# First-layer token tiles of 256, 384, 384 and 512 tokens, with attention chunks taken two iterations sooner

**Trace summary.** How to read it: one execution, slowest core, us unless ns; L and a number is a source line. 1 busy time by engine, 2 the same in 40 slices (tenths; PEclk the granted TensorE clock), 3 DMA queues, 4 the chain that set the end, 5 groups by cost and what they waited for, 6 DMA issues and landing times.

```text
span 884.4 us, 13404 instructions
## 1 busy us (share of the span) xinstructions
PE 877.2 (99%) x5306; PEld 738.2 (83%) x5306; DVE 402.6 (46%) x710; ACT 284.8 (32%) x575; POOL 2.0 (0%) x11
## 2 busy tenths in 40 slices
PE   8999999999999999999999999999999999999998
PEld 8899988888888888888888888888888888888886
DVE  7987674444555444431242454343242343333232
ACT  3643232223223222322433434332322322322332
POOL 0000000000000000000000000000000000000000
PEclk9999999999999999999999999999999999999999
DMA  7966645323333431214411300200200200000000
GB/s 228 301 178 168 154 105 142 83 78 115 84 86 98 146 91 42 78 26 130 143 37 53 107 1 1 72 0 1 72 1 1 71 1 1 37 0 1 36 1 36
DMA packets 79438, 66.47 MB, mean 75 GB/s; under 512 B 46480, under 2 KB 65168, under 8 KB 79376
## 3 DMA queue, kind: packets, MB, share of 16 engines
q1 hardware_dynamic: 79376, 65.62, 25.2%
HBM read 46.20 MB, written 14.68 MB: 69 GB/s over the span
## 4 chain that ended last, share of the span: by engine, by line
PE 97%; DVE 1%; DMA 1%; issue 0%; SPq 0%; ACT 0%; DVEq 0%
PE acc_ps L463 45%; PE up_ps L445 15%; PE up_ps L446 15%; PE up_ps L447 15%; PE bank_a L376 3%; PE bank_t L410 1%; PE bank_t L403 1%; PE up_ps L410 1%; PE up_ps L426 1%; PE up_ps L473 1%; DMA att_in<-alpha 0%; DVE win_lo L715 0%; DVE kk L623 0%; DMA x_new<-y 0%; PE bank_b L376 0%
## 5 line engine op out<-in xcount | busy, mean ns | idle before, releaser
L463 PE MATMUL acc_ps<-g_hi,wout_hi 128*128 128x512 f32 (+1 forms) x624 | 235.2, 377 | 0.6 <-DVE wout_lo L715 0.5
L445 PE MATMUL up_ps<-x_hi,win_hi 128*128 128x512 f32 (+1 forms) x624 | 232.8, 373 | 0.7 <-DVE x_lo L687 0.7
L463 PE MATMUL acc_ps<-g_hi,wout_lo 128*128 128x512 f32 (+1 forms) x624 | 232.7, 373 | 0.0
L463 PE MATMUL acc_ps<-g_lo,wout_hi 128*128 128x512 f32 (+1 forms) x624 | 232.6, 373 | 0.0
L446 PE MATMUL up_ps<-x_lo,win_hi 128*128 128x512 f32 (+1 forms) x624 | 232.6, 373 | 0.0
L447 PE MATMUL up_ps<-x_hi,win_lo 128*128 128x512 f32 (+1 forms) x624 | 232.5, 373 | 0.0
L693 DVE TENSOR_TENSOR h<-h 128x512 f32<-128x512 f32 x96 | 66.4, 692 | 243.4 <-ACT h L547 243.4
L699 DVE TENSOR_TENSOR g_lo<-h,g_hi 128x512 fp32r<-128x512 f32 (+1 forms) x208 | 133.2, 642 | 89.8 <-ACT g_hi L542 89.7
L540 ACT ACTIVATE h<-up_ps 128x512 f32<-128x512 f32 (+1 forms) x112 | 60.1, 536 | 272.2 <-PE up_ps L447 266.8
L547 ACT ACTIVATE h<-up_ps 128x512 f32<-128x512 f32 x96 | 57.4, 598 | 262.9 <-PE up_ps L447 262.9
L463 PEld LDWEIGHTS acc_ps<-g_hi,wout_hi 128*128 128x128 f32 x624 | 117.4, 188 | 22.5 <-DVE wout_lo L715 1.0
(11 more groups left out here) (87 smaller groups left out, 485.6 us busy)
## 6 DMA issues: line engine op xcount, KB each, us to landing
att_in<-alpha SPq DMA_DIRECT2D x24, 258.5 KB, 3.3
att_in<-k SPq DMA_DIRECT2D x24, 256.0 KB, 4.2
att_in<-q SPq DMA_DIRECT2D x24, 256.0 KB, 4.3
stage<-w_in SPq DMA_DIRECT2D x16, 384.0 KB, 5.1
stage<-w_out SPq DMA_DIRECT2D x16, 384.0 KB, 3.3
turned_dram<-y SPq DMA_DIRECT2D x20, 256.0 KB, 4.3
kk_tok<-turned_dram SPq DMA_DIRECT2D x80, 64.0 KB, 2.8
att_in<-v SPq DMA_DIRECT2D x24, 192.0 KB, 2.9
```

The source lines that it names most:

```text
L445: pe.matmul(bank, win_hi[:, c, w], x_hi[:, c, cols], start=(c == 0), stop=False)
L463: last = pe.matmul(acc_ps[c][:, wide], a, b, start=(m == 0 and i == 0), stop=(m == MT - 1 and i == 2))
```

**Timings so far.**

| | before |
|---|---|
| time, median of 3 runs | 886.09 us (885.96 to 886.47) |
| profiled execution: time, span | 886.12 us, 884.4 us |
| granted TensorE clock | 1.00 |
| TensorE matmuls busy | 877.2 us, 99% of the span |
| VectorE busy | 402.6 us, 46% |
| ScalarE busy | 284.8 us, 32% |
| chain that ended last, by engine | PE 97%, DVE 1%, DMA 1% |
| TensorE's waits, over the whole span | 3.8 us in five waits, the last of them 37 us after the start |

**Computes.**

```python
for t in range(S):
    state = alpha[:, :, t, :, None] * state + einsum('bhd,bhe->bhde', k[:, :, t], v[:, :, t])
    y[:, :, t] = einsum('bhd,bhde->bhe', q[:, :, t], state)
x = y.transpose(0, 2, 1, 3).reshape(3072, 384)
h = x @ w1_in                       # 384 x 2048
x = (h * tanh(softplus(h))) @ w1_out
h = maximum(x @ w2_in, 0)
out = (h * h) @ w2_out
```

**Patch.** The first layer's tiles are 2, 3, 3, 4, 4, 4, 4 chunks, still seven tiles of 16 iterations and 24 chunks. In `chunk_at` the offset is 8 in place of 6, which puts every step of every chunk from chunk 3 on two iterations sooner; the input split comes at step 7 in place of 8, which makes it three iterations sooner. The loads of chunks 3, 4 and 5 stand further ahead in the queue of transfers. A tile of 384 tokens lies across two 512-wide blocks of the buffer between the layers, so its store can be two transfers, and the waits on them count accordingly.

```diff
-FIRST = (2, 2, 4, 4, 4, 4, 4)
+FIRST = (2, 3, 3, 4, 4, 4, 4)
...
-SCAN, SCALE, SCORES, VALUES, INPUT = -3, -2, 0, 4, 8
+SCAN, SCALE, SCORES, VALUES, INPUT = -3, -2, 0, 4, 7
...
 def chunk_at(it, step):
-    s, rest = divmod(it - step + 6, 4)
+    s, rest = divmod(it - step + 8, 4)
     return s if rest == 0 and EARLY <= s < CHUNKS else None
...
+        def stored(n):
+
+            return sum((START[t + 1] + 3) // 4 - START[t] // 4 for t in range(n)) * Q
...
             def store_mid(n):
                 sp.wait_ge(res_ready, (n + 1) * KD)
-                to, col = divmod(START[n] * P, TILE)
-                wide = FIRST[n] * P
-                sp.dma_start(mid[to, :, :, col:col + wide], res[:, :, 0:wide]).then_inc(mid_stored, Q)
+                for to in range(START[n] // 4, (START[n + 1] + 3) // 4):
+
+                    a, b = max(START[n], 4 * to), min(START[n + 1], 4 * to + 4)
+                    sp.dma_start(mid[to, :, :, (a - 4 * to) * P:(b - 4 * to) * P],
+                                 res[:, :, (a - START[n]) * P:(b - START[n]) * P]).then_inc(mid_stored, Q)
...
             move_y(1)
+            load_chunk(3)
             load_weights(0, 4)
             load_weights(0, 5)
+            load_values(3)
             load_weights(1, 0)
             load_weights(1, 1)
             move_y(2)
-            load_chunk(3)
-            load_values(3)
+            load_chunk(4)
             load_weights(0, 6)
             load_weights(1, 2)
             load_weights(0, 7)
             load_weights(1, 3)
-            load_chunk(4)
             load_values(4)
+            load_chunk(5)
             load_weights(1, 4)
             load_weights(1, 5)
-            load_chunk(5)
             load_weights(1, 6)
...
-                if s % 4 == 0 and s >= 8:
-                    store_mid(s // 4 - 2)
+                if s % 4 == 1 and s >= 9:
+                    store_mid((s - 9) // 4)
...
-                    wait(act, mid_stored, n * Q)
+                    wait(act, mid_stored, stored(n))
```

More of the change, by code:

```diff
@@ L335, in _ @@
             sp.wait_ge(inc_done, CHUNKS)
-            sp.wait_ge(mid_stored, 4 * Q)
+            sp.wait_ge(mid_stored, stored(3))
             load_mid(0)
@@ L342, in _ @@
             store_mid(N1 - 1)
-            sp.wait_ge(mid_stored, N1 * Q)
+            sp.wait_ge(mid_stored, stored(N1))
             for n in range(N2 - 1):
@@ L557, in read_acc @@
                 if n < N1:
-                    wait(act, mid_stored, n * Q)
+                    wait(act, mid_stored, stored(n))
                 else:
-                    act.wait_ge(mid_stored, N1 * Q)
+                    act.wait_ge(mid_stored, stored(N1))
                     wait(act, out_stored, (n - N1) * Q)
```

**After the run.** The edit cost 0.86% of the run time.

| | before | after |
|---|---|---|
| time, median | 886.09 us | 893.63 us |
| profiled execution: time, span | 886.12 us, 884.4 us | 893.63 us, 891.9 us |
| mean granted TensorE clock | 1.00 | 0.996 |
| first down projection starts | 29.31 us | 32.48 us |
| first up projection of tile 1 starts | 65.81 us | 73.09 us |

The changed kernel takes 1.0086 times as long, 95% interval 1.0075 to 1.0097: slower by 7.5 us, outside the predicted range of 885.8 to 889.6 us. Its five executions lie between 891.48 and 896.56 us, with mean granted clocks of 0.994 to 0.998, where those of before spread over half a microsecond.

The account below looks back on a forecast made before the run. From 24.67 us on TensorE was taken to set the time; 886.1 + 0.2 (tile 0) + 1.2 (start of tile 1) = 887.5 us, matmuls counted 0. Range 885.8 to 889.6 us; faster 0.07, same 0.53, slower 0.40.

Parts of the forecast that it names:

- Matmuls cost the same in sum: First layer's tiles: two 384-wide tiles cost what a 256- and a 512-wide one cost together, 0.173 us per 384-wide matmul; counted 0.
- Waits of TensorE in tile 0: Tile 0: first down projection held up about 1 us, old waits of about 1 us gone; net about +0.2 us.
- VectorE's order: Tile 0: chunk 3's scan, 1.22 us, comes ahead of the output weights' first split, delaying the first down projection about 1 us.
- way to slower: Through all of tile 0, VectorE and crowded transfers fall behind, some 2 us more than counted, giving 889.5 us; slower 0.40.
- The old waits in tile 0: Iterations 3 to 6: waits of about 1 us go, as the weight splits come with less between them.
- Start of tile 1: Chunk 4's input split in iteration 15: chain of about 2.2 us plus 0.2 against a 1.08 us down projection; stall about 1.2 us.

**Why the prediction was wrong.**

The change costs 7.5 us (886.1 to 893.6 us) because it asks for two things sooner than they can be fed, the first block of the output weights and the input of tile 1. In the profiled execution the first is the larger: chunk 3's loads were put ahead of that weight block in the queue, so TensorE's first down projection starts 3.2 us late (32.48 against 29.31 us), and 2.1 us more are lost behind it, at half clock and to a wait for chunk 4's turned keys. The second is a wait of 2.0 us at the start of tile 1. Together that is 7.3 us, by which tile 1 starts later (73.09 against 65.81 us); everything behind its start takes 818.8 us against 818.6 us. The runs show that mending one of the two does not do: with the first block of the output weights sent ahead of chunk 3's keys, queries and values the kernel still took 891.92 us, and with the tiles of before put back 889.61 us.

Step by step:

- Matmuls cost the same in sum: right. 384-wide iterations of 18 matmuls start 3.12 us apart, 0.173 us for each, as worked out from the 256- and 512-wide ones.
- Waits of TensorE in tile 0, put at about +0.2 us net: this is the step that failed. They came to 5.3 us, the 3.2 and the 2.1 us above. The prediction costed VectorE's order (chunk 3's scan ahead of the first split of the output weights, about 1 us) and put the place of the moved transfers at nothing in the sum, without a reason; it named crowded transfers only in its way to slower. The transfers decide: chunk 3's 962.5 KB went ahead of a weight block that was issued at 24.1 us as before, and that was read at 31.3 in place of 28.1 us. With the moved transfers alone, on the old tiles and the old schedule, the kernel took 889.07 us, 2.8 us more. The scan itself was costed rightly: with the first block of the output weights sent ahead of chunk 3's keys, queries and values, VectorE had the block in time, the scan still stood ahead of its split, and the first down projection started 0.9 us late (30.22 us).
- The old waits in tile 0 were to go and give back 1 us. They did go, but other losses took their place. From the first down projection to the first up projection of iteration 7 TensorE took 10.6 us before and 12.1 us in the changed kernel at half clock; with its long wait filled by matmuls that nobody reads, so that the clock stayed up, it took 9.8 us. What is won so is then lost again: VectorE has no gap from 39.15 to 49.8 us, behind it a weight transfer that waits for a split holds up the queue in which chunk 4's turned keys stand, and the new schedule needs these keys two iterations sooner. Their load ends at 62.8 us, and TensorE waits for it.
- Start of tile 1, a wait of 1.2 us: the place was rightly foreseen, but the wait was 2.0 us. (The terms given for it, 2.2 plus 0.2 less 1.08 us, make 1.3 us.) The sum followed the chain over ScalarE and took VectorE to be free at its end, but `x_lo` stands behind all that VectorE has in program order: it could have started at about 71.6 us, 0.55 us behind `x_hi`, and started at 72.49 us. Two runs show the same. In the kernel before, with only chunk 3's input split moved to the last iteration ahead of tile 1, the wait was 2.9 us, as two scans stood ahead of it, and the time 890.81 us. In the changed kernel, with chunk 4's input split an iteration sooner, 1.2 us of wait were left, since chunk 6's scaling stood ahead of it.
- The clock was taken as constant. It fell to 0.50 for 6.8 us, of which the last 6.0 us lie behind the first wait. The Trainium skill, "TensorE: Matmul & The Clock Gate", section "Terms", puts the penalty of throttled time at about that time multiplied by one less the share of pulses that pass; an estimate by it is 3.4 us here. The kernel's time does not bear that out: with that wait filled with matmuls the clock stayed at 1.00 in the profiled execution, and it still took 892.96 us against 893.63 us (medians 893.38 and 893.63 us), as VectorE and the keys' transfers then set the pace of that stretch. Behind a wait at tile 1, where TensorE sets the pace, the fall cost more: 1.5 us in the traces of two kernels.
- The stated way to slower (VectorE and crowded transfers falling behind, for some 2 us) was the right direction; the moved transfers and the moved schedule, on the old tiles, came to 3.4 us (889.61 us).

In parts, by medians, with the changes put in one behind the other: the transfers 2.8 us, the attention two iterations sooner 0.5 us, the tiles 4.0 us. In another order the parts would differ, as the scan's 0.9 us hides behind the late block. Of the 4.0 us, the traces show 2.2 us as wait and pace of the tiles. The rest lies ahead of tile 1, in work that the kernels with and without the new tiles share, and it differs from execution to execution: the block was read at 30.2 to 31.3 us in four kernels that have the same order of transfers. How much of the rest belongs to the tiles stays open.

**What to carry to other kernels.**

When a load is moved forward in a queue, list what now stands behind it and when that is first needed: here 962.5 KB ahead of one weight block cost about 3 us at once. A chain to a deadline ends on an engine that runs in program order, so add what stands ahead of the last step there, and not only the steps of the chain. When a wait is found, look at the granted clock behind it, and then ask who sets the pace there before pricing it: filling a wait of 2.7 us won 0.25 us by medians, less than the spread, where VectorE was full.

**What the runs showed of the hardware.**

- After waits of 2.1, 2.7 and 2.9 us the granted clock fell to 0.50 (the 1.2 GHz level), and matmuls of 256 columns started 0.213 us apart in place of 0.120 us; about 1 us ahead of the first two of these waits lay a shorter one, of 0.8 and 0.4 us. After waits of 2.0 us it fell in one profiled execution (at tile 1, with the output weights loaded first) and not in three others (the changed kernel and the one with the filled wait, both at tile 1; the one with the old tiles, at the first down projection).
- Kernels with such a wait spread over 0.5 to 5.1 us between executions (891.48 to 896.56 us for the changed one, mean clocks 0.998 to 0.994); the kernel before spread over 0.5 us.
- A 384-wide matmul of this type takes 0.173 us, a 256-wide one 0.120 us and a 512-wide one 0.226 us: a fixed part of about 0.013 us and the columns at 2.4 GHz. At half clock the 256-wide one takes 0.213 us, the columns at 1.2 GHz and nothing beside them.
